# Attention scores as tiles of 128 queries of one head, two heads in the two row halves of TensorE, in a fused attention and mixture-of-experts kernel

## The diff under test

Blocks 8, 1 and 0 keep the tile of 64 queries of both heads, with block-diagonal Q. Blocks 2 to 7 become six tiles: 128 queries (blocks 2i and 2i+1) of one head, against 128(i+1) keys, for i = 3, 2, 1. The left operand is dense Q in the 64 partitions of that head, so the two heads' products use rows 0 to 63 and 64 to 127 of TensorE, and write different PSUM banks. The first 64 queries of such a tile must not see its last 64 keys: a bf16 product of a row of ones (over those 64 queries) with a row of -8e9 is added into that corner. There are still 9 tiles and 25 transposed chunks a pair. The PSUM sets no longer swap between even and odd pairs, tiles are grouped (8, 1, 0), (i=3), (i=2), (i=1), reciprocals come in three groups, `PT` is laid out by head first, and unit 1 is copied in three pieces.

```diff
+BOTH = (8, 1, 0)
+TILES = [(None, b) for b in BOTH] + [(h, i) for i in (3, 2, 1) for h in range(2)]
+KEYS = [BLOCK * (i + 1) if h is None else P * (i + 1) for h, i in TILES]
-GROUPS = [(8, 6), (7, 5, 1), (4, 2, 3, 0)]
+GROUPS = [(0, 1, 2), (3, 4), (5, 6), (7, 8)]
+GROUP_END = [3, 5, 7, 9]
+S_COL = [0, 576, 704, 0, 512, 0, 512, 0, 512]
+S_READY = [1, 1, 1, 2, 3, 4, 5, 6, 7]
+BANK_END = [3, 3, 3, 4, 5, 6, 7, 8, 9]
+SUM_GROUPS = [(0, 3), (3, 5), (5, 9)]
-UNITS = [((8, 1, 0, 4),), ((6, 1, 0, 4),), ((7, 1, 0, 4),), ((5, 1, 0, 3), (8, 1, 4, 1)), ((4, 1, 0, 3),), ((2, 2, 0, 2),), ((0, 2, 0, 1),)]
+UNITS = [((0, 0, 4),), ((0, 4, 1), (1, 0, 1), (2, 0, 1)), ((3, 0, 4),), ((4, 0, 4),), ((5, 0, 3),), ((6, 0, 3),), ((7, 0, 2), (8, 0, 2))]
...
             def load_q(n, t):
                 for h in range(2):
                     half = slice(HD * h, HD * h + HD)
-                    sp.dma_start(qbd[t][half, :, half], qT[ds(n, 1), half, :].rearrange("o d (b q) -> (o d) b q", b=NBLK)).then_inc(q_in[t], 16)
+                    sp.dma_start(qbd[t][half, :, half], qT[ds(n, 1), half, 0:NBOTH * BLOCK].rearrange("o d (b q) -> (o d) b q", b=NBOTH)).then_inc(q_in[t], 16)
+                sp.dma_start(qd[t][:], qT[ds(n, 1), :, NBOTH * BLOCK:SEQ].rearrange("o d s -> (o d) s")).then_inc(q_in[t], 16)
...
+            dve.wait_ge(bd_zero, 6)
+            for h in range(2):
+                dve.memset(mask_rows[HD * h:HD * h + 1, 0:BLOCK], 1.0).then_inc(mask_set, 1)
+                dve.memset(mask_vals[HD * h:HD * h + 1, :], MASKED).then_inc(mask_set, 1)
...
-            def score(n, t, g, b):
-                left = qbd[t][:, b, :]
-                for k0 in range(0, KEYS[b], 512):
-                    k1 = min(k0 + 512, KEYS[b])
-                    col = S_COL[b] + k0
-                    bank = 2 * ((t + g) % 2) + col // 512
-                    last = pe.matmul(psS[:, bank, col % 512:col % 512 + k1 - k0], left, kd[t][:, k0:k1], start=True, stop=True)
...
+            def scores_both(t):
+                for k in GROUPS[0]:
+                    for k0 in range(0, KEYS[k], 512):
+                        k1 = min(k0 + 512, KEYS[k])
+                        col = S_COL[k] + k0
+                        last = pe.matmul(psS[:, col // 512, col % 512:col % 512 + k1 - k0], qbd[t][:, QSLOT[k], :], kd[t][:, k0:k1],
+                                         start=True, stop=True)
+                last.then_inc(s_done, 1)
+
+            def scores_heads(t, g):
+                places = []
+                for k in GROUPS[g]:
+                    h, i = TILES[k]
+                    half = slice(HD * h, HD * h + HD)
+                    dst = psS[:, 2 * (g % 2) + h, S_COL[k] % 512:S_COL[k] % 512 + KEYS[k]]
+                    pe.matmul(dst, qd[t][half, P * (i - 1):P * i], kd[t][half, 0:KEYS[k]], start=True, stop=False)
+                    places.append((half, dst[:, KEYS[k] - BLOCK:KEYS[k]]))
+                for half, dst in places:
+                    pe.matmul(dst, mask_rows[half, :], mask_vals[half, :], start=False, stop=True).then_inc(s_done, 1)
+
+            def scores(n, t, g):
+                if not (isinstance(n, int) and n == 0 and g < 2):
+                    pe.wait_ge(exp_done, NBLK * n + (GROUP_END[2] - NBLK, 0, GROUP_END[0], GROUP_END[1])[g])
+                if g == 0:
+                    scores_both(t)
+                else:
+                    scores_heads(t, g)
...
                 scores(n + 1, 1 - t, 1)
                 transposes(n, t, 4)
                 transposes(n, t, 5)
-                scores(n + 1, 1 - t, 2, slice(0, 2))
+                scores(n + 1, 1 - t, 2)
                 transposes(n, t, 6)
-                scores(n + 1, 1 - t, 2, slice(2, 4))
+                scores(n + 1, 1 - t, 3)
                 values(n, t)
```

More of the change, by code:

```diff
@@ L36 @@
 NBLK = SEQ // BLOCK
-KEYS = [BLOCK * (b + 1) for b in range(NBLK)]
-CHUNKS = [(b + 2) // 2 for b in range(NBLK)]
-POFF = [P * sum(CHUNKS[:b]) for b in range(NBLK)]
+BOTH = (8, 1, 0)
+NBOTH = len(BOTH)
+QSLOT = [sorted(BOTH).index(b) for b in BOTH]
+TILES = [(None, b) for b in BOTH] + [(h, i) for i in (3, 2, 1) for h in range(2)]
+KEYS = [BLOCK * (i + 1) if h is None else P * (i + 1) for h, i in TILES]
+CHUNKS = [(n + P - 1) // P for n in KEYS]
+POFF = [P * sum(CHUNKS[:k]) for k in range(len(TILES))]
 PCOLS = P * sum(CHUNKS)
-KC = CHUNKS[-1]
-GROUPS = [(8, 6), (7, 5, 1), (4, 2, 3, 0)]
-TILE_ORDER = [b for g in GROUPS for b in g]
-GROUP_END = [2, 5, 9]
+PADDED = [k for k in range(len(TILES)) if KEYS[k] % P]
+KC = CHUNKS[0]
+GROUPS = [(0, 1, 2), (3, 4), (5, 6), (7, 8)]
+GROUP_END = [3, 5, 7, 9]
 NG = len(GROUPS)
[L49 to L54, removed]
+S_COL = [0, 576, 704, 0, 512, 0, 512, 0, 512]
+S_READY = [1, 1, 1, 2, 3, 4, 5, 6, 7]
+BANK_END = [3, 3, 3, 4, 5, 6, 7, 8, 9]
+NS = S_READY[-1]
+SUM_GROUPS = [(0, 3), (3, 5), (5, 9)]
+NSUM = len(SUM_GROUPS)
+MASKED = -8.0e9
 WARM = 44
@@ L59 @@
 PART = [0, XC, SEQ]
-UNITS = [((8, 1, 0, 4),), ((6, 1, 0, 4),), ((7, 1, 0, 4),), ((5, 1, 0, 3), (8, 1, 4, 1)), ((4, 1, 0, 3),), ((2, 2, 0, 2),), ((0, 2, 0, 1),)]
-UNIT_NORMED = [1, 2, 3, 4, 6, 8, 9]
+UNITS = [((0, 0, 4),), ((0, 4, 1), (1, 0, 1), (2, 0, 1)), ((3, 0, 4),), ((4, 0, 4),), ((5, 0, 3),), ((6, 0, 3),), ((7, 0, 2), (8, 0, 2))]
+UNIT_NORMED = [1, 3, 4, 5, 6, 7, 9]
 NU = len(UNITS)
 NU_DVE, NU_ACT = 4, 3
-PSTEP = 7
-PBLOCKS = PSTEP * 4 + NBLK
+PSTEP = 7 * BLOCK
+PT_COLS = 4 * PSTEP + SEQ
 O_SPLIT = 6
@@ L151, in build @@
         kd = [sb(f"kd{t}", [P, SEQ], F32, a) for t in range(2)]
-        qbd = [sb(f"qbd{t}", [P, NBLK, P], F32, a) for t in range(2)]
+        qbd = [sb(f"qbd{t}", [P, NBOTH, P], F32, a) for t in range(2)]
+        qd = [sb(f"qd{t}", [P, SEQ - NBOTH * BLOCK], F32, a) for t in range(2)]
+        mask_rows = sb("mask_rows", [P, P], BF16, a)
+        mask_vals = sb("mask_vals", [P, BLOCK], BF16, a)
         wst = sb("wst", [P, WCOLS], F32, a)
@@ L155, in build @@
         vd = [sb(f"vd{t}", [P, 2, KC, HD], F32, a) for t in range(2)]
-        prob = sb("prob", [P, PCOLS + 2 * P], F32, a)
-        PT = sb("PT", [P, PBLOCKS, 2, HD], F32, a)
+        prob = sb("prob", [P, PCOLS], F32, a)
+        PT = sb("PT", [P, 2, PT_COLS], F32, a)
         nmax = [sb(f"nmax{t}", [P, NBLK], F32, a) for t in range(2)]
@@ L252, in build @@
         bd_zero = sem("bd_zero")
+        mask_set = sem("mask_set")
         k_scaled = sem("k_scaled")
@@ L333, in build @@
         block = ctx.enter_context(nc.Block())
-        NZERO = 5 + 5 + 1 + 2
+        NZERO = 5 + len(PADDED) + 2
         NCONST = 4
@@ L358, in x_chunk, with p_tile @@
             return xT[:, ds(TB // XC * i, TB // XC), kc, :]
[L360 to L371, removed]
-        def unit_parts(t, u):
[L375 to L386, removed]
+        def p_tile(k):
+            return prob[:, POFF[k]:POFF[k] + KEYS[k]]
@@ new lines, in s_tile, with turned @@
+        def s_tile(g, k):
+            return psS[:, 2 * (g % 2):2 * (g % 2) + 2, :].rearrange("p b n -> p (b n)")[:, S_COL[k]:S_COL[k] + KEYS[k]]
+        def unit_parts(t, u):
+            def turned(first, n):
+                return psT[:, (t + u) % 2, first * P:(first + n) * P]
+            if u == 0:
+                dst = PT[:, :, 8 * BLOCK:8 * BLOCK + 4 * PSTEP].rearrange("p h (c s) -> p c h s", s=PSTEP)[:, :, :, 0:BLOCK]
+                return [(dst, turned(0, 4).rearrange("p (c h q) -> p c h q", c=4, h=2))]
+            if u == 1:
+                last = PSTEP * 4 + 8 * BLOCK
+                return [(PT[:, :, last:last + BLOCK], turned(0, 1).rearrange("p (h q) -> p h q", h=2)),
+                        (PT[:, :, BLOCK:2 * BLOCK], turned(1, 1).rearrange("p (h q) -> p h q", h=2)),
+                        (PT[:, :, 0:BLOCK], turned(2, 1).rearrange("p (h q) -> p h q", h=2))]
+            if u == 6:
+                dst = PT[:, :, P:P + 2 * PSTEP].rearrange("p h (c s) -> p h c s", s=PSTEP)[:, :, :, 0:P]
+                return [(dst, turned(0, 4).rearrange("p (h c q) -> p h c q", h=2, c=2))]
+            h, i = TILES[UNITS[u][0][0]]
+            n = i + 1
+            dst = PT[:, h, P * i:P * i + n * PSTEP].rearrange("p (c s) -> p c s", s=PSTEP)[:, :, 0:P]
+            return [(dst, turned(0, n).rearrange("p (c q) -> p c q", c=n))]
@@ L517, in _ @@
                 pool.memset(ap, 0.0).then_inc(zeroed, 1)
-            for t, b in [(0, b) for b in range(0, NBLK, 2)] + [(1, 0)]:
-                pool.memset(prob[:, p_off(t, b) + KEYS[b]:p_off(t, b) + P * CHUNKS[b]], 0.0).then_inc(zeroed, 1)
+            for k in PADDED:
+                pool.memset(prob[:, POFF[k] + KEYS[k]:POFF[k] + P * CHUNKS[k]], 0.0).then_inc(zeroed, 1)
             def scale_k(n, t):
@@ L553, in normalise @@
             def normalise(n, t):
[L554 to L562, removed]
+                for s, (k0, k1) in enumerate(SUM_GROUPS):
+                    groups = known(pool, NSUM * n + s + 1)
+                    pool.wait_ge(zeroed, NZERO)
+                    pool.wait_ge(rinv_done, groups)
```

(71 more changed lines are left out.)

## What the kernel has to compute

```python
def _attn_ref(q, k, v):                      # q, k, v: 4 x 8 heads x 576 x 64, float32
    block, scale = 64, 1.0 / np.sqrt(64)
    scores = scale * np.matmul(q, k.transpose(0, 1, 3, 2))
    mask = (pos[:, None] // block) >= (pos[None, :] // block)
    scores = np.where(mask, scores, -1e9)
    scores = scores - np.max(scores, axis=-1, keepdims=True)
    attn = np.exp(scores)
    attn = attn / (np.sum(attn, axis=-1, keepdims=True) + 1e-09)
    return np.matmul(attn, v)
# then: max of x@w1, x@w2, x@w3, relu, @w_out; then a routed layer of 8 experts (unchanged)
```

## Where the time went without the edit

| | |
|---|---|
| median of 3 runs | 607.05 us (606.92 to 607.07) |
| profiled execution | 609.5 us, span 607.6 us |
| granted TensorE clock, mean | 0.993 of full speed |
| busy: PE / DVE / ACT / POOL | 96% / 65% / 40% / 41% of the span |
| score matmuls (L1270) | 320 instructions, 92.6 us busy, 12% of the chain of waits |
| transposes (L1322) | 400 instructions, 55.7 us busy, 8% |
| products with V (L1300) | 512 instructions, 46.9 us busy, 8% |

### One profiled run, no edit

The page is one execution under the profiler, slowest core; times in us unless marked ns, Lnnn a source line. Parts: engine busy times, 40 slices in busy tenths (PEclk is TensorE's granted clock), DMA queues, the critical chain, the costliest instruction groups (busy, mean ns, idle before and its releaser), DMA issues.

```text
span 607.6 us, 11609 instructions
## 1 busy us (share of the span) xinstructions
PE 583.1 (96%) x3394; PEld 492.0 (81%) x3394; DVE 395.9 (65%) x1107; ACT 241.3 (40%) x594; POOL 250.3 (41%) x295
## 2 busy tenths in 40 slices
PE   7999999999999999999999999999999996989994
PEld 5677677777768998998999999899899874767772
DVE  4676676766762111785488388488559878588882
ACT  3676675665762112122112112111211451566661
POOL 2856667567653110131132023023122331177775
PEclk8999999999999999999999999999999999999998
DMA  6353443534511302001000100200102610999710
GB/s 162 70 145 88 135 118 97 144 96 116 136 46 46 122 1 105 1 1 70 36 1 33 73 0 0 104 0 0 69 35 84 247 70 5 378 417 374 301 33 18
DMA packets 42458, 60.37 MB, mean 99 GB/s; under 512 B 25709, under 2 KB 29933, under 8 KB 39232
## 3 DMA queue, kind: packets, MB, share of 16 engines
q1 hardware_dynamic: 40576, 57.60, 28.5%
q0 software_dynamic: 1856, 2.44, 1.3%
HBM read 50.36 MB, written 11.45 MB: 102 GB/s over the span
## 4 chain that ended last, share of the span: by engine, by line
PE 87%; DMA 4%; DVE 4%; issue 2%; SPq 1%; ACT 1%; DVEq 0%; POOL 0%; POOLq 0%; ACTq 0%
PE psS L1416 37%; PE psS L1270 12%; PE psT L1461 8%; PE psO L1300 8%; PE psT L1322 8%; PE psT L1482 5%; PE psS L1461 4%; PE psS L1482 4%; DMA rows<-token_list 2%; DMA raw<-x_rows,rows_get 1%; DMA qbd<-qT 1%; PE psS L1477 1%; DVE nmax L934 1%; DVE PT L940 0%; DVE xgL L1128 0%
## 5 line engine op out<-in xcount | busy, mean ns | idle before, releaser
L1416 PE MATMUL psS<-xsH,WH 128*128 128x384 f32 x432 | 145.8, 337 | 1.2 <-ACT m L810 1.2
L1416 PE MATMUL psS<-xsH,WL 128*128 128x384 f32 x432 | 144.5, 335 | 0.0
L1416 PE MATMUL psS<-xsL,WH 128*128 128x384 f32 x432 | 144.5, 335 | 0.0
L629 POOL TENSOR_TENSOR hL<-hmax,hH 128x384 fp32r<-128x384 f32 x36 | 43.8, 1217 | 208.0 <-ACT hH L814 198.3
L1002 DVE SCALAR_TENSOR_TENSOR dot_junk<-xo,w9b 128x512 bf16<-128x512 f32 x135 | 105.0, 833 | 0.0
L1270 PE MATMUL psS<-kd,qbd 128*128 128x512 f32 (+7 forms) x320 | 92.6, 422 | 2.5 <-DMA qbd<-qT 1.8
L562 POOL TENSOR_SCALAR prob<-prob,rinv 128x576 f32<-128x576 f32 (+2 forms) x144 | 78.7, 564 | 32.2 <-DVE rinv L929 32.1
L934 DVE TENSOR_REDUCE nmax<-psS 128x1 f32<-128x576 f32 (+2 forms) x144 | 64.4, 485 | 33.0 <-PE psS L1270 29.9
L1416 PEld LDWEIGHTS psS<-xsH,WH 128*128 128x128 f32 x432 | 81.1, 188 | 1.6 <-ACT m L810 1.4
L1416 PEld LDWEIGHTS psS<-xsL,WH 128*128 128x128 f32 x432 | 81.1, 188 | 0.2
L1416 PEld LDWEIGHTS psS<-xsH,WL 128*128 128x128 f32 x432 | 81.1, 188 | 0.0
(11 more groups left out here) (180 smaller groups left out, 835.2 us busy)
## 6 DMA issues: line engine op xcount, KB each, us to landing
raw<-wexp SPq DMA_DIRECT2D x24, 1024.0 KB, 9.2
wst<-wpack SPq DMA_DIRECT2D x16, 384.0 KB, 4.6
kraw<-kT SPq DMA_DIRECT2D x16, 288.0 KB, 3.5
qbd<-qT SPq DMA_DIRECT2D x32, 144.0 KB, 4.0
out<-xo SPq DMA_DIRECT2D x18, 256.0 KB, 2.1
x_rows<-xo SPq DMA_DIRECT2D x18, 256.0 KB, 2.3
vd<-v_main SPq DMA_DIRECT2D x16, 256.0 KB, 3.1
w9b<-w SPq DMA_DIRECT2D x1, 2304.0 KB, 9.8
```

Of the source, the lines that this page charges most:

```text
L1416: last = pe.matmul(psS[:, m, 0:TB], w_up(wb, m, kc, j), xb[:, kc, :], start=(kc == 0 and r == 0), stop=(kc == DC - 1 and r == 2))
```

## Forecast, written ahead of the run

The prediction took TensorE to set the pace in attention; 3 us saved on scores over 15 pairs plus about 1 us on Q's first load made 4 us less, so 603 us, range 593 to 612.

## Measured

About level: a run takes 0.34% less time than it did.

| | before | after |
|---|---|---|
| median of 9 runs | 607.40 us (606.60 to 610.91) | 605.89 us (603.27 to 606.34) |
| ratio of after to before | | 0.9966, 95% interval 0.9950 to 0.9982 |
| span of the profiled execution | 607.6 us | 604.1 us |

The change makes the kernel 0.34% faster: 2.1 us by the ratio, with an interval of 1.1 to 3.0 us, and 1.5 us by the medians; 4 us were forecast. The two profiled executions differ by 3.5 us.

What follows compares the result with a forecast made beforehand.

Steps and rivals of the forecast that it cites:

- TensorE sets the pace of attention: In attention, the chain of waits runs through TensorE without a gap, about 11.0 us a pair, 5.3 us of it scores.
- The heads overlap in one of four passes: Head tiles' scores: only head 0's second and head 1's first pass overlap; scores 5.05 us, 0.2 us less a pair.
- Transposes stay the same: In each attention pair, TensorE's transposes, like the products with values, were to take as long as before.
- With full overlap: Attention scores: 1.0 us a pair saved, some 0.3 us back as a wait for group 0's exponentials; kernel about 595 us.
- VectorE, ScalarE and GpSimd stay within their slack: The other engines get 7% more columns and two small copies, which was to fit within their slack.
- The first load of Q saves 1 us: At the start, Q's load, 5.43 us on the chain, has three blocks in 256-byte pieces instead of nine: about 1 us less.
- Sum: Whole kernel: 3 us less over the 15 pairs and about 1 us less for loading Q, 4 us less in all.

## Afterwards

### Why the prediction was wrong: the overlap was full, and most of it was given back

The main cause: the scores became 1.2 us a pair cheaper, but TensorE then stood waiting, above all for one copy on VectorE, and the pair of heads became only 0.23 us shorter. With that copy moved ahead of two small operations the kernel took 600.31 us instead of 605.89 us.

- **TensorE sets the pace of attention; the scores are 5.3 us of a pair of 11.0 us.** Right for the kernel before, but for 0.14 us a pair in which TensorE waited for a copy and which the profile does not list as idle. After the change it holds only in part.
- **The heads overlap in one of four passes, so the scores fall by 0.2 us a pair.** This step failed. A float32 product runs as two passes, and I took the passes to start strictly one behind the other, with the second pass of head 0 in front of the first of head 1. The trace shows two passes starting in the same 0.02 us, and with both heads put into one row half only one. Two heads of 512 keys took 0.96 us; in one row half the same four passes took 1.82 us. The Trainium skill says as much on the page "TensorEngine Tiling (Array Packing)", section Tiling Modes: tiles run independently, and different ones can load weights and multiply in parallel; by that rule, the trace agrees, with 0.96 against 1.82 us. The scores fell by 1.2 us a pair, from 5.3 to 4.1 us, not by 0.2 us.
- **Transposes stay the same.** This failed too. The stretches of transposes took 3.8 us a pair instead of 2.8 us. Of that, about 0.35 us is the wait for the copy and about 0.2 us that for the exponentials; the remaining 0.4 us stayed when all waits were gone, in the kernel with both heads in one row half. It lies in the transposes that stand next to products of 64 rows.
- **With full overlap, 1.0 us a pair is saved and 0.3 us comes back as a wait for the exponentials of the first group.** The wait came, with about 0.2 us: the profile lists 0.16 us as idle, and the six transposes in front took 1.03 us where they took 0.81 us without any wait. The exponentials of the kernel before ended at 109.54 us and that group of scores started at 109.83 us, so the margin was 0.3 us, not 0.45 us. The saving was added up too low: the same terms with full overlap (1.4 us for the full-height tiles, 1.9 us for the heads, 0.75 us for corners and changes) give 4.05 us of scores, 1.2 us less than 5.3 us, and 4.1 us was measured. The end of this branch, 595 us, was still too good, for it left out the transposes above and the two points that follow.
- **VectorE, ScalarE and GpSimd stay within their slack.** This failed, and it is the main cause of the small result. The slack of VectorE is wide as a share (78% busy in attention), and nil at one place: the copy that frees the buffer for the last unit of transposes stood behind the maxima of two 512-wide tiles and the reciprocals of the first group. In the kernel before, that unit started 0.05 us after the copy's end (110.79 and 110.84 us), in the changed kernel as well (109.31 and 109.36 us): TensorE waited for it in both, for 0.14 us a pair before and 0.36 us after. With the copy moved ahead of the two small operations, and nothing else changed, the pair fell from 10.78 to 10.38 us and the kernel from 605.89 to 600.31 us. So of the 1.2 us saved a pair, 0.2 us arrived; 0.6 us went in waits, most of it for this copy, and 0.4 us in slower transposes.
- **The first load of Q saves 1 us.** The first scores start 1.9 us earlier (at 5.63 us instead of 7.50 us), and all of it was lost again before the first products with V, which start 0.2 us later than before. The prologue has more and shorter groups, which wait on the exponentials of one another; TensorE idled for 1.7 us in one piece, and behind that the clock was at its lower level, 1.2 GHz, for 6.8 us instead of 3.4 us. In that stretch the eight passes of a first group of scores and the seven transposes took 3.22 and 1.70 us, and 1.71 and 0.94 us where the gaps were filled with products on zeros. The filled kernel starts its first products with V 2.0 us earlier. Of the Trainium skill's page "TensorE: Matmul & The Clock Gate", section Part 1, the rule that the clock follows how busy TensorE has been agrees with this.
- **Sum.** Of the 4 us forecast, 3 us were to come from the pairs and 1 us from the load of Q. In the profiled executions attention ends 3.05 us earlier, nearly all of it from the pairs (13 x 0.23 us). That the pairs gave what was forecast is luck: a saving on the scores that was put 1.0 us a pair too low was cancelled by waits and slower transposes that were left out. The term for Q gave nothing. The times differ by less than the traces, 2.1 us by the ratio. The clock goes with that: seven of the nine runs after have a mean granted clock of 0.990 to 0.992, nine runs of the kernel before, taken beside the experiments, have 0.994 to 0.997, and the fastest run after, 603.27 us, is the one at 0.997. The profiled execution of the kernel before had 0.993 and, with 609.5 us, took longer than all nine of those, so the two traces overstate the gain. The trace of the filled kernel shows that such a low stretch can also fall in the middle of the expert layer, so the share of it that the change causes is shown for the prologue only. What sets the remaining 0.2 us or so of waiting on the exponentials a pair was not tried.

### What to carry to other kernels

When a change makes the engine that sets the pace faster, look in the old trace, for each instruction of it that waits for another engine, at how long before its start the releasing instruction ended. Here 0.05 us was no margin but a wait that was already there, though no idle time was listed: in the waits that the profile does list, the same 0.05 us stood between release and start (109.31 and 109.36 us for the copy, 108.08 and 108.13 us for the exponentials). The gain stops at such a place, however idle the other engine is on average. Then look at what stands in front of that instruction in its queue; two small operations moved behind a copy were worth more here (5.2 us by the ratios) than the new tiling by itself (2.1 us). Look at the prologue by itself too: an earlier start that leaves TensorE idle can be paid back in clock.

### What was not expected of the hardware

- Float32 products of 64 rows in the two row halves of TensorE overlap in both of their passes, though the kernel issues head 0's whole product ahead of head 1's (a product is one call in the kernel and two instructions in the trace; what puts them side by side can't be read there): 0.96 us for 2 x 512 columns, against 1.82 us in one half and 1.73 us for 1024 columns at full height.
- The row halves are not free to enter: two heads of 512 columns took 0.96 us, where half of the 1.73 us for 1024 columns at full height is 0.87 us. Transposes of full height take longer beside such a group: eight of them ahead of a row-half group took 0.97 us, and 0.87 us ahead of a full-height one.
- A corner mask for two heads, in bf16, took 0.12 us a group up to the next start, 0.37 us a pair, beside the 2.0 us a pair that the scores took longer with both heads in one row half.
